# Attention and routed experts in one kernel: first four heads' q and k by rows, gates on POOL, left tokens summed in one bank

## The chip, the cores and the metric

The kernel runs on one core of one Trainium2 chip. The metric is the device time in microseconds from launch to end; the median of three runs counts. Engines are named as in the profile: PE (TensorE), PEld (its weight loads), DVE (VectorE), ACT (ScalarE), POOL (GpSimd) and SP (SyncE, which only issues DMAs).

## What is computed

Three stages follow each other: causal attention of 16 heads (2 batches of 8, 576 tokens, width 64) mixed by a gate with a retrieval from a memory matrix; a dense layer 512 to 2048 to 512 on the 1152 tokens; and a mixture of 8 experts (512 to 1024 to 512) in which each token goes to the expert of its largest logit.

```python
scores = scale * q @ k.T                       # causal mask, softmax with 1e-9
local = softmax(scores) @ v
q_p = phi(q)                                   # phi(x) = x + 1 for x > 0, else exp(x)
mem_out = (q_p @ M_prev) / (q_p @ z_prev + 1e-6)
g = 1 / (1 + exp(-beta))                       # one per head
x = g * mem_out + (1 - g) * local              # tokens x 512
h = x @ w_in                                   # 512 -> 2048
g = where(h >= 1, h, where(h <= -1, 0, (h + 1) ** 2 / 4))
x = g @ w_out
e = argmax(x @ w_gate); gate = softmax(x @ w_gate)[e]
out = gate * (relu(x @ w1[e]) @ w2[e])         # at most `capacity` tokens per expert
```

## The kernel before

**Attention.** Heads are worked in pairs (NPAIR = 8): one tile of 128 partitions holds both heads' 64 columns. The loop has nine rounds; in round r the engines work on the scores and row maxima of pair r and, interleaved, on the transposes of the probabilities, the product with v and the sum of pair r - 1. Each engine's order is written out by hand; semaphores tie them together.

q and k must lie with the head's width on the partitions. `load_blocks` brings them in four DMAs per pair and tensor, in pieces of 32 numbers (128 bytes), laid out so that one DVE instruction (`turn_q`, `turn_k`; 32x32 blocks transposed within the tile) gives qT and kT. SP issues q of pair 0 and pairs 1 of q and k first, ACT the gate input and k of pair 0. The memory `mz`, v (by rows, 256-byte pieces, three DMAs per pair: `load_tiles`) and the weights of the dense layer follow on SP.

PE first turns a dummy tile 24 times (`keep_running`). `scores(i, u)` makes the scores of pair i for query tile u (3, 2, 1, 0, and 4 for the tail of 64 rows, in which both heads share a tile through `qblk`). DVE's `row_max` adds the mask, writes the scores to `prob` and their maxima to `negmax`, which frees the bank; ACT's `exp_s` makes exponentials and row sums; DVE's `row_factor` inverts these sums (`rl`); POOL's `scale_prob` multiplies by them and by the gate; PE's `turn_prob(j, 0..6)` turns the result in the two banks `bank_pt`, from which ACT (0 to 2) and DVE (3 to 6, `copy_pt`) copy it. `memory(i)` is the product with the memory, `scale_memory` its division (`mem`), `values` and `last_values` the products with v. Before, `memory` wrote to `bank_a`, where the next pair's first scores go, so these wait for `s_mn`. The gates (`gates()`) are five small instructions on DVE.

**Dense layer and experts.** Three chunks follow chunk 0 of 288 tokens each; float32 is split in a high and a low part where precision needs it. Chunk 0 is routed first. The expert of the first token ("main") is applied to chunk 0 as a whole at the end; all tokens not handled so are "left" (at most 32 in this form, FEW; more take another path). Their token numbers, gates and experts are scattered to `few_d` in DRAM and read back as `tab_few`. The left tokens' rows of x are gathered (`x_few`, by POOL), sent through the dense layer again (`few_hidden`, `few_turned`, the product with `wout`), and through three experts: the main one and two others, whose weights (8 MB) SP loads after `tab_few` (`expert_weights`). Before, each expert k had its own result bank and its own `y_few[k]`, scaled in four instructions by DVE, and stored by POOL with an indirect DMA of 32 rows of 2 KB; rows of tokens that belong to another expert have an index out of bounds and are skipped. The rows of chunk 0 (`y_row`) are turned by PE behind the last product of the main expert and stored by three indirect DMAs.

## Time and profile before

| | us |
|---|---|
| median of 3 runs | 328.02 (325.74 to 328.11) |
| the profiled execution, its own time | 327.84 |
| its span, first to last instruction | 326.0 |
| PE busy | 306.8 (94%) |
| DVE busy | 208.6 (64%) |
| ACT, POOL busy | 143.5, 143.1 (44% each) |
| mean granted clock of PE | 0.989 |

The span lies 1.8 us under the execution's time; the rest is ahead of the first and behind the last instruction. A granted clock of 1.00 is 2.4 GHz and 0.50 is 1.2 GHz. An engine's idle time matters only where another waits for what it does next.

### The profile page before, as it was taken

The page shows a single profiled execution, that of the slowest core. Times are in us where ns is not written, and L with a number is a line of the kernel's source. Part 1 is how long each engine was busy: PE and PEld are TensorE (multiplying, and loading weights), DVE is VectorE, ACT ScalarE, POOL GpSimd, SP SyncE. Part 2 cuts the span into 40 slices and gives each one's busy share as a digit, 9 for nine tenths or more (in the row PEclk, how much of TensorE's full clock was granted, in tenths as well). Part 3 has the DMA queues.
Part 4 walks back from the last instruction along what each step waited for, and adds up shares of the span by engine and source line. Part 5 has one row for each costly group of instructions (what it writes and reads, how often), then busy time and mean ns, then how long its engine had stood idle before and what let it go on. Part 6 is the DMA issues. An engine that isn't in the chain of part 4 may idle for free.

```text
span 326.0 us, 7000 instructions
## 1 busy us (share of the span) xinstructions
PE 306.8 (94%) x2708; PEld 250.0 (77%) x2708; DVE 208.6 (64%) x547; ACT 143.5 (44%) x318; POOL 143.1 (44%) x166
## 2 busy tenths in 40 slices
PE   6779999999999999989999999999999999989990
PEld 6446666676677988858999989898998877756680
DVE  6877998999976456695866378567665623412222
ACT  1875857767865244645533343344334222002020
POOL 4255997998998100825850031603430070610302
PEclk9989999999999999999999999999999999999997
DMA  6797878871457400000002139420140191199700
GB/s 106 120 229 178 187 162 200 212 186 53 149 149 171 153 0 2 0 2 2 0 2 48 26 141 373 76 38 0 27 79 8 33 414 72 16 398 414 281 2 8
DMA packets 81955, 38.47 MB, mean 118 GB/s; under 512 B 72933, under 2 KB 72933, under 8 KB 80896
## 3 DMA queue, kind: packets, MB, share of 16 engines
q1 hardware_dynamic: 78192, 37.05, 40.5%
q0 software_dynamic: 1088, 0.64, 0.7%
q10 hardware_dynamic: 2640, 0.30, 0.6%
q8 instruction: 23, 0.38, 0.5%
q14 instruction: 12, 0.10, 0.1%
HBM read 32.67 MB, written 5.56 MB: 117 GB/s over the span
## 4 chain that ended last, share of the span: by engine, by line
PE 81%; DVE 7%; DMA 4%; SPq 3%; issue 2%; ACT 1%; POOL 0%; POOLq 0%; DVEq 0%
PE bank_a L1550 15%; PE bank_b L1550 15%; PE bank_out L1507 6%; PE bank_pt L1609 4%; PE bank_b L1609 4%; PE bank_a L1484 3%; PE bank_pt L1462 3%; PE bank_a L1449 3%; SPq L449 2%; PE bank_a L1751 2%; PE bank_out L1583 2%; PE bank_out L1504 2%; PE bank_b L1444 2%; PE bank_b L1751 2%; DMA x_few<-x_d,few_row 2%
## 5 line engine op out<-in xcount | busy, mean ns | idle before, releaser
L644 POOL TENSOR_SCALAR prob<-prob,rl,gate_loc 128x512 f32<-128x512 f32 (+3 forms) x64 | 41.2, 660 | 18.9 <-DVE rl L1063 18.9
L1550 PE MATMUL bank_a<-x_hi,win_hi 128*128 128x288 f32 x128 | 39.2, 306 | 0.0
L1550 PE MATMUL bank_b<-x_hi,win_hi 128*128 128x288 f32 x128 | 38.1, 298 | 0.0
L1550 PE MATMUL bank_a<-x_lo,win_hi 128*128 128x288 f32 x128 | 37.8, 295 | 0.0
L1550 PE MATMUL bank_b<-x_lo,win_hi 128*128 128x288 f32 x128 | 37.8, 295 | 0.0
L1550 PE MATMUL bank_a<-x_hi,win_lo 128*128 128x288 f32 x128 | 37.7, 295 | 0.0
L1550 PE MATMUL bank_b<-x_hi,win_lo 128*128 128x288 f32 x128 | 37.6, 294 | 0.0
L799 ACT ACTIVATE prob<-prob,negmax 128x512 f32<-128x512 f32 (+3 forms) x64 | 35.0, 549 | 4.3 <-DVE negmax L1013 4.3
L710 POOL DMA_INDIRECT few_d<-row,slot_l x12 | 12.7, 1057 | 49.4 <-DVE jobs_f L1278 38.1
L856 ACT ACTIVATE g_raw<-bank_a,biases 128x576 f32<-128x576 f32 x16 | 11.9, 742 | 50.8 <-DVE sq L1128 50.8
L673 POOL TENSOR_TENSOR x_lo<-xT,x_hi 128x1152 fp32r<-128x1152 f32 x4 | 11.3, 2816 | 47.5 <-ACT x_hi L812 47.5
L1134 DVE TENSOR_TENSOR g_raw<-g_raw,sq 128x576 f32<-128x576 f32 x32 | 28.9, 902 | 2.3 <-ACT sq L857 2.3
L1128 DVE TENSOR_SCALAR sq<-bank_a 128x576 f32<-128x576 f32 x16 | 12.1, 756 | 26.6 <-PE bank_a L1550 26.5
L1550 PEld LDWEIGHTS bank_a<-x_hi,win_hi 128*128 128x128 f32 x128 | 24.0, 188 | 3.5 <-issue 3.4
L724 POOL TENSOR_TENSOR wo_lo<-wout,wo_hi 128x512 fp32r<-128x512 f32 x16 | 21.2, 1329 | 12.6 <-ACT wo_hi L872 12.6
L857 ACT ACTIVATE sq<-sq,biases 128x576 f32<-128x576 f32 x32 | 24.5, 766 | 0.0
L1550 PEld LDWEIGHTS bank_b<-x_hi,win_lo 128*128 128x128 f32 x128 | 24.1, 188 | 0.0
L1550 PEld LDWEIGHTS bank_a<-x_hi,win_lo 128*128 128x128 f32 x128 | 24.1, 188 | 0.0
L1550 PEld LDWEIGHTS bank_a<-x_lo,win_hi 128*128 128x128 f32 x128 | 24.1, 188 | 0.0
L1550 PEld LDWEIGHTS bank_b<-x_lo,win_hi 128*128 128x128 f32 x128 | 24.0, 188 | 0.0
L1550 PEld LDWEIGHTS bank_b<-x_hi,win_hi 128*128 128x128 f32 x128 | 24.0, 187 | 0.0
L856 ACT ACTIVATE g_raw<-bank_b,biases 128x576 f32<-128x576 f32 x16 | 11.9, 741 | 24.4 <-DVE sq L1128 22.8
(278 smaller groups left out, 759.5 us busy)
## 6 DMA issues: line engine op xcount, KB each, us to landing
w_sb<-in_moe_w_dram SPq DMA_DIRECT2D x6, 2048.0 KB, 13.3
win_raw<-in_moe_w_in_dram SPq DMA_DIRECT2D x4, 1024.0 KB, 7.1
wout<-in_moe_w_out_dram SPq DMA_DIRECT2D x4, 1024.0 KB, 5.8
win_raw<-in_moe_w_in_dram SPq DMA_DIRECT2D x1, 4096.0 KB, 13.9
qn<-in_q_dram SPq DMA_DIRECT2D x32, 72.0 KB, 4.9
out_dram<-zero_row SPq DMA_DIRECT2D x8, 288.0 KB
x_d<-x_rows SPq DMA_DIRECT2D x32, 72.0 KB, 2.0
v_sb<-in_v_dram SPq DMA_DIRECT2D x16, 128.0 KB, 2.5
```

The source lines that it names most:

```text
L644: pool.tensor_scalar(prob[u][:, h, :], prob[u][:, h, :], rl[:, c:c + 1], gate_loc[:, 2 * j + h:2 * j + h + 1], ALU.mult, ALU.mult).then_in ...
L710: pool.indirect_dma_start(out=few_d[:, :], out_offset=bass.IndirectOffsetOnAxis(ap=slot_l[:, r:r + 1], axis=0), in_=row[:, r, :], in_offse ...
L724: pool.tensor_tensor(wo_lo[:, f % WSLOTS, :], wout[:, f, :], wo_hi[:, f % WSLOTS, :], ALU.subtract).then_inc(s_wol, 1)
L799: last = act.activation(p, p, ACT.Exp, scale=-1.0, bias=negmax[:, c:c + 1], accum_out=rsum[:, c:c + 1])
L856: act.activation(g_raw[:, 2 * d:2 * d + 2, :], h_bank(d), ACT.Relu, bias=biases[:, 1:2]).then_inc(s_re, 1)
L857: act.activation(sq[d % 2][:, :, :], sq[d % 2][:, :, :], ACT.Square, scale=0.5, bias=biases[:, 0:1]).then_inc(s_sq, 1)
L1128: dve.tensor_scalar(sq[d % 2][:, :, :], h_bank(d), -1.0, 1.0, ALU.max, ALU.min).then_inc(s_c, 1)
L1134: dve.tensor_tensor(g_raw[:, two, :], g_raw[:, two, :], sq[d % 2][:, :, :], ALU.add).then_inc(s_g, 1)
L1507: last = pe.matmul(bank_t[part, c * P:NFULL * P], v_sb[j % 2][:, c, h, :], probT[:, h, c * KSTEP + c * P:c * KSTEP + NFULL * P], start=Fal ...
L1550: last = pe.matmul(h_bank(d)[:, t, :], w[:, m, f:f + P], x[c % 2][:, m, :], start=(m == 0 and n == 0), stop=(m == KT - 1 and n == 2))
L1609: last = pe.matmul(y_bank[m], w[:, f % WSLOTS, part], x, start=(f == 0 and n == 0), stop=(f == FT - 1 and n == 2))
L1751: last = pe.matmul(e_bank(f)[:, 0:SLOTS], w1_sb[0][:, m, f * P:f * P + P], x2T[:, m, :], start=(m == 0), stop=(m == DT - 1))
```

## The change

Ahead of the loop, q and k of pairs 0 and 1 come by rows through `load_tiles` (`q_rows`, `k_rows`): k of both pairs on ACT's queue, ahead of all else there, the gate input and q of pair 0 first on SP, q of pair 1 behind the memory. PE turns each in five transposes (`turn_rows`), DVE copies the result from the bank to qT or kT. Pairs 2 to 7 are loaded and turned as before; `load_q(3)` and `load_k(3)` lose a wait. The dummies are 10 instead of 24. The gates are made on POOL, but for the reciprocal. The product with the memory of pair 0 goes to `bank_out`. DVE's and ACT's order in rounds 0 and 1 is written anew.

At the end the table of left tokens is read four times, once for each group of 32 partitions; SP waits for the gathered rows (`s_fx`) before it issues the two other experts' weights; the turning of chunk 0's rows moves behind the product with `wout`; each expert's hidden values are multiplied by the token's gate if it is the token's expert, else by 0 (`few_gate`, in `few_relu`); the second products of all three experts add up in `bank_o`; one copy and one indirect store of 128 pieces of 512 bytes follow.

```diff
-            load_q(0)
-            load_q(1)
-            load_k(1)
+            sp.dma_start(gate_in[:, :].rearrange("p (b h) -> p b h", b=B),
+                         beta.rearrange("(a c h) -> a c h", a=1, c=1).broadcast_to([P, B, H])).then_inc(s_beta, 16)
+            load_tiles(sp, q_rows[0], q3[0:2, :, :], s_qrow[0])
             sp.wait_ge(s_zero, 1)
             load_memory()
+            load_tiles(sp, q_rows[1], q3[2:4, :, :], s_qrow[1])
...
-            sp.dma_start(tab_few[:, :], few_d[:, :]).then_inc(s_tabf, 16)
+            for g in range(GROUPS):
+                sp.dma_start(tab_few[FEW * g:FEW * (g + 1), :], few_d[:, :]).then_inc(s_tabf if g == 0 else s_tabg, 16)
+            sp.wait_ge(s_fx, 16)
             sp.wait_ge(s_job, 1)
...
+            pool.wait_ge(s_gates, 1)
+            pool.tensor_scalar(gate_inv[:, :], gate_mem[:, :], 1.0, None, ALU.add).then_inc(s_gates, 1)
             tail_block(0)
+            gates()
...
-            for k in range(OTHERS + 1):
-                pool.wait_ge(s_kye, GROUPS * (k + 1))
-                to_out(y_few[k][:, :], few_id[:, k:k + 1]).then_inc(s_out, 16)
+            pool.wait_ge(s_kye, 1)
+            pool.wait_ge(s_fid, 7)
+            pool.indirect_dma_start(out=pieces[:, :], out_offset=bass.IndirectOffsetOnAxis(ap=few_id[:, 0:1], axis=0),
+                                    in_=y_few[:, :], in_offset=None, bounds_check=GROUPS * N - 1, oob_is_err=False).then_inc(s_out, 16)
...
-            load_blocks(act, kn[0], k3[0:2, :, :], s_k[0])
+            for n in range(2):
+                load_tiles(act, k_rows[n], k3[2 * n:2 * n + 2, :, :], s_krow[n])
...
-                    for g in range(NPA):
-                        copy_pt(r - 1, g)
+                    copy_pt(r - 1, 0)
+                    copy_pt(r - 1, 1)
+                    if r == 1:
+                        exp_s(0, 4)
...
+                    if r == 1:
+                        below_zero(1)
+                        exp_q(1)
...
                 act.wait_ge(s_kh, k + 1)
-                act.activation(h_few[k][:, :], k_banks[0][k][:, 0:F_PART], ACT.Relu).then_inc(s_khe, 1)
+                act.wait_ge(s_fid, 6)
+                act.activation(h_few[k][:, :], k_banks[0][k][:, 0:F_PART], ACT.Relu, scale=few_gate[:, k:k + 1]).then_inc(s_khe, 1)
...
+            def copy_q(n):
+
+                dve.wait_ge(s_qt, n + 1)
+                if n == 0:
+                    dve.tensor_copy(qT[0][:, :], bank_b[:, 0:S]).then_inc(s_qe, 1)
+                else:
+                    dve.tensor_copy(qT[1][:, 0:NFULL * P], bank_pt[0][:, :])
+                    dve.tensor_copy(qT[1][:, NFULL * P:S], bank_pt[1][:, 0:TAIL]).then_inc(s_qe, 1)
+
+            def copy_k(n):
+
+                dve.wait_ge(s_kt, n + 1)
+                dve.tensor_copy(kT[n][:, :], (bank_out, bank_a)[n][:, 0:S]).then_inc(s_ke, 1)
 
...
+            copy_k(0)
+            copy_q(0)
+            row_max(0, 3)
+            row_max(0, 2)
+            phi(0)
             gates()
-            turn_q(0)
-            turn_k(0)
-            phi(0)
+            row_max(0, 1)
+            row_max(0, 0)
+            row_factor(0, 0)
+            copy_q(1)
+            copy_k(1)
             dve.wait_ge(s_tail, 3)
-            for r in range(NPAIR + 1):
+            row_max(0, 4)
+            scale_memory(0)
...
                 if r < NPAIR:
                     row_max(r, 3)
-                if r > 0:
-                    copy_pt(j, 3)
+                if r == 1:
+                    row_factor(0, 1)
+                copy_pt(j, 3)
                 if r < NPAIR:
                     row_max(r, 2)
-                if r > 0:
-                    copy_pt(j, 4)
-                    copy_pt(j, 5)
+                if r == 1:
+                    turn_q(2)
+                copy_pt(j, 4)
+                copy_pt(j, 5)
                 if r < NPAIR:
                     row_max(r, 1)
                     row_max(r, 0)
                     row_factor(r, 0)
-                if r == 0:
-                    turn_q(1)
-                    turn_k(1)
-                if r > 0:
-                    copy_pt(j, 6)
-                if r == 0:
-                    scale_memory(0)
+                if r == 1:
+                    phi(1)
+                    turn_k(2)
+                copy_pt(j, 6)
                 if r < NPAIR:
                     row_max(r, 4)
                 if r < NPAIR - 1:
                     phi(r + 1)
...
-            rows_out(0, lambda r: main_gate[:, r:r + 1])
-
             dve.wait_ge(s_f2, 1)
             dve.tensor_copy(x2_few[:, :], f_bank[2][:, 0:P]).then_inc(s_f2e, 1)
+            dve.wait_ge(s_er, 1)
+            dve.tensor_scalar(y_row[0][:, :], row_banks[0][0:ST, :], main_gate[:, 0:1], None, ALU.mult).then_inc(s_ere, 1)
             dve.wait_ge(s_f2, 2)
             dve.tensor_copy(x2_fewT[:, :, :], f_bank[3][:, 0:P].rearrange("p (m w) -> p m w", w=FEW)).then_inc(s_f2e, 1)
-            for k in range(OTHERS + 1):
-                dve.wait_ge(s_ky, k + 1)
-                for g in range(GROUPS):
-                    dve.tensor_scalar(y_few[k][:, DM_PART * g:DM_PART * (g + 1)],
-                                      k_banks[2][k][FEW * g:FEW * (g + 1), 0:DM_PART],
-                                      tab_few[:, 0:1], None, ALU.mult).then_inc(s_kye, 1)
+            for r in range(1, slot_tiles):
+                dve.wait_ge(s_er, r + 1)
+                dve.tensor_scalar(y_row[r][:, :], row_banks[r][0:ST, :], main_gate[:, r:r + 1], None, ALU.mult).then_inc(s_ere, 1)
+            dve.wait_ge(s_ky, 1)
+            dve.tensor_copy(y_few[:, :], bank_o[:, 0:DM_PART]).then_inc(s_kye, 1)
...
+            def turn_rows(dst, src, tiles):
+
+                for t in tiles:
+                    at = t * P if len(tiles) > 1 else 0
+                    last = pe.transpose(dst[:, at:at + rows[t]], src[0:rows[t], t, :, :].rearrange("p h d -> p (h d)"),
+                                        ident[0:rows[t], 0:rows[t]])
+                return last
+
+            def turn_q(n):
+
+                pe.wait_ge(s_qrow[n], 48)
+                if n == 0:
+                    turn_rows(bank_b, q_rows[0], range(NT)).then_inc(s_qt, 1)
+                else:
+                    turn_rows(bank_pt[0], q_rows[1], range(NFULL))
+                    turn_rows(bank_pt[1], q_rows[1], (NFULL,)).then_inc(s_qt, 1)
+
+            def turn_k(n):
+
+                pe.wait_ge(s_krow[n], 48)
+                if n == 1:
+                    pe.wait_ge(s_mx, NMX - 1)
+                turn_rows((bank_out, bank_a)[n], k_rows[n], range(NT)).then_inc(s_kt, 1)
+
             def turn_prob(j, g):
...
+                if j == 0 and g == 0:
+                    pe.wait_ge(s_qe, 2)
...
                 pe.wait_ge(s_phi, i + 1)
                 if i == 0:
                     pe.wait_ge(s_z, 64)
-                pe.wait_ge(s_mx, NMX * i + 8)
+                else:
+                    pe.wait_ge(s_mx, NMX * i + 8)
...
-                for _ in range(n):
-                    pe.transpose(bank_pt[0][:, 0:P], ident[:, :], ident[:, :])
-
-            keep_running(24)
+                for i in range(n):
+                    at = (NT - 1) * STRIDE + i % 2 * P
+                    pe.transpose(bank_out[:, at:at + P], ident[:, :], ident[:, :])
+
+            keep_running(10)
+            turn_k(0)
+            turn_q(0)
...
                     memory(r)
+                if r == 0:
+                    turn_q(1)
+                    turn_k(1)
                 if r > 0:
                     last_values(j)
...
             last.then_inc(s_f2, 1)
+            expert_rows(0)
             pe.wait_ge(s_f2e, 1)
             pe.transpose(f_bank[3][:, 0:P], x2_few[:, :], ident[:, :]).then_inc(s_f2, 1)
             pe.wait_ge(s_f2e, 2)
-            pe.wait_ge(s_ere, slot_tiles)
...
+                if k < 2:
+                    pe.wait_ge(s_ere, k + 1)
...
+                if k == 0:
+                    pe.wait_ge(s_ere, slot_tiles)
                 for f in range(ET):
                     for g in range(GROUPS):
-                        last = pe.matmul(k_banks[2][k][FEW * g:FEW * (g + 1), 0:DM_PART],
+                        last = pe.matmul(bank_o[FEW * g:FEW * (g + 1), 0:DM_PART],
                                          h_fewT[k][:, f % 2, FEW * (f // 2):FEW * (f // 2 + 1)],
-                                         w2_sb[k][:, f, DM_PART * g:DM_PART * (g + 1)], start=(f == 0), stop=(f == ET - 1))
-                last.then_inc(s_ky, 1)
+                                         w2_sb[k][:, f, DM_PART * g:DM_PART * (g + 1)],
+                                         start=(k == 0 and f == 0), stop=(k == OTHERS and f == ET - 1))
+                if k == OTHERS:
+                    last.then_inc(s_ky, 1)
```

The first order is DVE's, in rounds 0 and the start of 1, before the change (ISA is the row maximum and its read-out; prob_85 and prob_84 are `prob` of query tiles 3 and 2, qT_74 and kT_75 pair 1's, qT_72 and kT_73 pair 0's and then pair 2's).

```order
L1061 TENSOR_SCALAR rl<-rsum 128x4
L1063 RECIPROCAL rl<-rl 128x4
L993 STREAM_TRANSPOSE qT_74<-qn_77 128x576
L1000 STREAM_TRANSPOSE kT_75<-kn_79 128x576
L1042 SCALAR_TENSOR_TENSOR nrm<-bank_a,gate_inv 128x10
L1046 RECIPROCAL nrm<-nrm 128x10
L1048 TENSOR_TENSOR mem_90<-bank_a,nrm 128x640
L1013 ISA prob_tail,negmax<-bank_b,tailmask 128x576
L1013 ISA negmax 128x1
L1054 SCALAR_TENSOR_TENSOR qpT_81<-qT_74,qpT_81 128x576
L1061 TENSOR_SCALAR rl<-rsum 128x5
L1063 RECIPROCAL rl<-rl 128x5
```

The same place on DVE after the change, from the factor of pair 0 to the second factor:

```order
L1104 TENSOR_SCALAR rl<-rsum 128x4
L1106 RECIPROCAL rl<-rl 128x4
L1023 COPY qT_74<-bank_pt 128x512
L1024 COPY qT_74<-bank_pt 128x64
L1029 COPY kT_75<-bank_a 128x576
L1056 ISA prob_tail,negmax<-bank_b,tailmask 128x576
L1056 ISA negmax 128x1
L1085 SCALAR_TENSOR_TENSOR nrm<-bank_out,gate_inv 128x10
L1089 RECIPROCAL nrm<-nrm 128x10
L1091 TENSOR_TENSOR mem_90<-bank_out,nrm 128x640
L1056 ISA prob_85,negmax<-bank_a,maskw 128x512
```

Two more maxima (prob_85 again) follow there before the second factor (rl, 128x5), which stood ahead of the round's first maximum before; phi of pair 1 has left this place, and the turns of pair 2's q and k stand further on.

On PE at the end, before the change (x2T and hT are the main expert's, w_sb_155 to 160 weights of the three experts):

```order
L1810 MATMUL bank_a<-ident,g_few 128x128 x4
L1767 MATMUL bank_pt<-ident,yT 96x128 x8
L1767 MATMUL bank_out<-ident,yT 96x128 x4
L1833 MATMUL bank_b<-wout,g_fewT 32x128 x64
L1838 MATMUL bank_b<-ident,x_few 128x128
L1847 MATMUL bank_pt<-w_sb_155,x_fewT 32x256 x16
```

and after it:

```order
L1905 MATMUL bank_a<-ident,g_few 128x128 x4
L1928 MATMUL bank_b<-wout,g_fewT 32x128 x64
L1862 MATMUL bank_pt<-ident,yT 96x128 x8
L1862 MATMUL bank_out<-ident,yT 96x128 x4
L1934 MATMUL bank_b<-ident,x_few 128x128
L1944 MATMUL bank_pt<-w_sb_162,x_fewT 32x256 x16
```

The twelve transposes of chunk 0's rows now stand between the product with wout and the turn of its result.

## Rows read from the trace of the kernel before

**Rows 1.** Windows: length, busy us (instructions) per engine, PEclk, DMA share, GB/s.

```profile
15.61:31.60 15.99, 13.82 (x98) 9.42 (x97) 12.18 (x39) 10.15 (x27) 9.88 (x14) 0.89 0.82 187
31.60:43.61 12.01, 11.97 (x101) 8.10 (x97) 11.57 (x34) 8.53 (x24) 10.61 (x11) 1.00 0.95 233
```

**Rows 2.** Timeline, 0 to 16 us: start, length, engine, line, out<-in, [idle].

```profile
2.03 5.38 PE L1664 MATMUL bank_pt<-ident 128*128 128x128 f32 x24 [2.03 <-POOL ident L609]
...
8.93 1.13 PE L1449 MATMUL bank_a<-kT,qT 64*128 64x512 f32 x4 [1.52 <-DVE kT L1000]
...
10.37 0.69 DVE L1013 CUSTOM_DVE_ANT_0 prob<-bank_a,maskw 128x512 f32<-128x512 f32 x1
...
12.69 1.12 PE L1444 MATMUL bank_b<-kT,qblk 128*128 128x512 f32 x2
```

**Rows 3.** DMA issues, 0:10 and 15:18 us: KB each, median us to landing.

```profile
qn<-in_q_dram SPq DMA_DIRECT2D x8, 72.0 KB, 4.1
...
gate_in<-in_beta_dram ACTq DMA_DIRECT2D x1, 8.0 KB, 4.5
...
v_sb<-in_v_dram SPq DMA_DIRECT2D x2, 128.0 KB, 2.5
```

**Rows 4.** PE groups by shape, 2:7.5 and 22:25 us: busy us, mean ns.

```profile
L1664 PE MATMUL bank_pt<-ident 128*128 128x128 f32 x24 | 5.4, 423 | 2.0 <-POOL ident L609 2.0
...
L1466 PE MATMUL bank_pt<-ident,prob 128*128 128x128 f32 x4 | 1.1, 434 | 0.0
```

**Rows 5.** Timeline, rounds 1 and 2 (15 to 37 us).

```profile
15.72 0.17 DVE L1042 SCALAR_TENSOR_TENSOR nrm<-bank_a,gate_inv 128x10 f32<-128x10 f32 x1 [0.16 <-PE bank_a L1484]
...
17.59 0.08 DVE L1013 DVE_READ_ACCUMULATOR2_ANT negmax<- 128x1 f32 x1
...
19.11 1.96 POOL L644 TENSOR_SCALAR prob<-prob,rl,gate_loc 128x256 f32<-128x256 f32 x4 [1.94 <-DVE rl L1063]
...
21.04 0.83 POOL L647 TENSOR_SCALAR prob_tail<-prob_tail,rl,gate_tail 128x576 f32<-128x576 f32 x1
...
21.69 1.65 PE L1449 MATMUL bank_a<-kT,qT 64*128 64x256 f32 x8 [1.54 <-DVE negmax L1013]
...
35.24 0.92 PE L1449 MATMUL bank_a<-kT,qT 64*128 64x256 f32 x8
...
36.79 0.69 DVE L1029 COPY probT<-bank_pt 128x512 f32<-128x512 f32 x1
```

**Rows 6.** Timeline, the end (291 to 322 us).

```profile
291.58 0.43 PE L1793 MATMUL bank_out<-ident,x_few 32*128 32x32 f32 x4 [1.23 <-DMA x_few<-x_d,few_row]
...
300.57 0.60 ACT L928 ACTIVATE g_fewT<-bank_a 128x512 f32<-128x512 f32 x1 [2.46 <-PE bank_a L1810]
...
302.09 3.70 PE L1833 MATMUL bank_b<-wout,g_fewT 128*32 128x128 f32 x128
...
305.86 0.29 DVE L1397 COPY x_few<-bank_b 128x128 f32<-128x128 f32 x1 [2.47 <-PE bank_b L1833]
...
306.92 3.66 PE L1847 MATMUL bank_pt<-w_sb,x_fewT 128*32 128x256 f32 x64 [0.38 <-DVE x_fewT L1399]
...
318.75 1.47 DVE L1403 TENSOR_SCALAR y_few<-bank_pt,tab_few 32x128 f32<-32x128 f32 x4 [0.27 <-PE bank_pt L1864]
...
321.02 0.87 POOL L744 DMA_INDIRECT out_dram<-y_few,few_id  x1 [0.87 <-DVE y_few L1403]
```

**Rows 7.** DMA issues, 280 to 326 us: median us to landing.

```profile
few_d<-row,slot_l POOLq DMA_INDIRECT x1, 2.0
...
x_few<-x_d,few_row POOLq DMA_INDIRECT x1, 5.9
```

**Rows 8.** Tile w_sb, first transfer to the other experts: issue ns, start.

```profile
L533 SPq DMA_DIRECT2D w_sb<-in_moe_w_dram x1: 653/653/653, 283.0 to 283.0; - x1
```

**Rows 9.** Window in which the weight transfers end.

```profile
306.00:308.00 2.00, 1.41 (x21) 0.81 (x25) 0.44 (x2) 0.00 (x0) 0.30 (x1) 1.00 0.73 264
```

**Rows 10.** The page's part 5, scatters of 96 indices: busy us, mean ns.

```profile
L710 POOL DMA_INDIRECT few_d<-row,slot_l x12 | 12.7, 1057 | 49.4 <-DVE jobs_f L1278 38.1
```

More of the change, by code:

```diff
@@ L124, in build_program @@
         mem = [sb(f"mem{p}", [P, NT, 2, D], F32)[0] for p in range(2)]
+        q_rows = [sb(f"q_rows{p}", [P, NT, 2, D], F32, at=xT_at + 4 * NT * P * p)[0] for p in range(2)]
+        k_rows = [sb(f"k_rows{p}", [P, NT, 2, D], F32, at=xT_at + 4 * NT * P * (2 + p))[0] for p in range(2)]
+        assert 16 * NT * P <= 4 * NPAIR * S
         maskw, _, _ = sb("maskw", [P, NFULL * P], F32)
@@ L258, in build_program @@
         s_k = [sem(f"s_k{p}") for p in range(2)]
+        s_qrow = [sem(f"s_qrow{p}") for p in range(2)]
+        s_krow = [sem(f"s_krow{p}") for p in range(2)]
+        s_qt = sem("s_qt")
+        s_kt = sem("s_kt")
         s_z = sem("s_z")
@@ L456, in _ @@
         def _(sp):
[L458 to L462 removed]
             def load_q(n):
[L466 removed]
+                if n > 3:
                     sp.wait_ge(s_qe, n - 1)
@@ L740, in _ @@
                                     bounds_check=N - 1, oob_is_err=False).then_inc(s_fx, 16)
+            pieces = out.rearrange("n (g c) -> (n g) c", g=GROUPS)
             def to_out(rows_of, ids):
@@ L1904, in work @@
                 expert(n + 1, nothing, nothing, nothing)
+                expert_rows(n + 1)
             jobs_of(pe, work)
```

123 lines of the change are left out of this document (68 added, 55 removed).

## The prediction

> **What bounds the kernel now.** I began with the windows by round. Their bounds are the first matmuls of the rounds. In a full round of the attention loop [rows 1] PE is busy 11.97 of 12.01 us, DVE 11.57. So from the third round on nothing but work on PE sets the time, and what is gained or lost before 31.60 us arrives at the end in full. Round 1 took 15.99 us for the same matmuls: 2.17 us of idle PE, and a granted clock of 0.89.
>
> Second, the timeline of the start [rows 2]. PE turns its dummy tile 24 times (2.03 to about 7.4 us) and then waits for q and k; scores of pair 0 start at 8.93, the first row maximum at 10.37. I call the latter R. From R to the third round (31.60) are 21.2 us.
>
> Third, the groups by shape [rows 4]. A 128x128 transpose lasts 423 ns in the first 7.5 us, 434 in 22 to 25 us, the one stretch with a granted clock of 0.50 (1.2 GHz), which is where the mean of 0.89 comes from; all else is at 1.00 (2.4 GHz). The dummies therefore ran at the lower level, whatever the clock column shows before its first change; The scores at 8.93 took 1.13 us for 1024 columns, where 768 took 0.92 at 35.24 and 1.65 in the slow stretch (21.69) [rows 2, 5]: the clock rose while or just after the dummies ran.
>
> Last, the end [rows 6]: one chain through PE, with small waits for a gather, for copies, and a last copy and store.
>
> **The start.** *Landing.* In the first microseconds size hardly matters: 72 KB of q in 128-byte pieces land 4.1 us after issue, the 8 KB gate input 4.5 us; later 128 KB of v in 256-byte pieces, the new form of q and k, need 2.5 [rows 3]. So the first tiles by rows need between 2.5 and 4.5; I take 3.8, near the cold rows, a little less as the pieces are halved. k is now first on ACT's queue, three DMAs of about 0.5 us from 0.78: the last is issued at 1.85 and lands at 5.65. q stands behind the gate input on SP: 2.25, so 6.05.
>
> The Trainium skill ("DMA: Bandwidth & Descriptors", anatomy of one DMA) puts most of a small DMA's time in a fixed part of about 2.0 us, plus bytes over 436 GB/s. By it, as an estimate, k and q would land at 4.0 and 4.5 and the kernel be some 1.6 us faster than my sum; the cold rows here are twice as long, and I go by them.
>
> *Turning.* Only 10 dummies are left, until about 4.2, so PE sits idle until 5.65 and I expect the lower clock. At 24 in 5.38 us a transpose starts every 0.215 us and the last lasts 0.42 [rows 2, 4]: five are 1.3 us. k is turned by 6.9, q from 6.75 to 8.0. The copy from PSUM of 128x512 took 0.69 [rows 5], of 128x576 then about 0.75. q is in place at 8.8, scores start at 8.85 instead of 8.93. At the lower clock the first four records need 1.13 x 1.8 = 2.05 (1.8: 1.65 against 0.92 [rows 5]). R = 8.85 + 2.05 + 0.3 = 11.2, or **+0.8 us**. Gates cost DVE one reciprocal instead of five small instructions; the rest lies on idle POOL. SP has seven issues here instead of twelve, so memory, v and weights come earlier, for which nobody waited long.
>
> **Rounds 0 and 1.** From R, with PE at the upper clock again: four row maxima 2.3 (10.37 to 12.69), tail scores and memory 2.8 (12.69 to 15.61, less a wait) [rows 1, 2], five transposes of q at the upper clock 0.75 (half the spacing), two copies 0.85. Only then can the first weights be turned, since q's turn uses their bank: R + 6.7, where before it was R + 5.2. DVE runs in parallel: maxima, phi and reciprocal, two small maxima, factor, about 5.2, then waits 0.5 for PE's turn.
>
> In round 1 DVE has k's copy 0.75, tail maximum and memory scaling 1.95 (15.72 to 17.67, [rows 5]), then the two big maxima 1.3: R + 10.7. PE comes to that point 3.64 after its first transposes (31.60 to 35.24, [rows 1, 5]), at R + 10.3, and waits 0.4, where before it waited 1.54 behind the two stream transposes. But row_factor(0, 1) now comes behind those maxima, and POOL's four scalings (1.96) and the tail's (0.83, [rows 5]) behind it. It starts at R + 11.1; the two larger end at R + 12.2, the rest at R + 13.9. PE, done with 0.92 of scores at R + 11.6, waits 0.6, then turns for 0.6 and waits 1.15. So the third round begins at R + 6.7 + 12.0 + 2.2 = R + 20.9, against R + 21.2: **-0.3 us**. What the edit wins at the maxima it gives back at POOL; the other part of the gain is that I count no stretch of lower clock here.
>
> **The end.** Gather: it is issued at 285.7 as before (291.6 less 5.9), landed 5.9 us later beside 2 MB transfers, while a scatter of the same queue on idle DMA takes 2.0 [rows 7]. Bounds 2.0 and 5.9; I take 2.7, as queue and form are the scatter's. PE's wait of 1.23 [rows 6] goes: **-1.15**. SP now waits for the landing (about 288.4) and, with a register load, issues the 8 MB of weights at 289, not 283.0 [rows 8]. They ended at about 307.4 [rows 9], so now at 313.5, and the third of the four equal transfers 6 us before. The third expert's first product, its user, began 3.66 after 306.92 and now 1.0 earlier, at 309.6; its second product began 1.8 before 318.7, now at 315.9 [rows 6]. Hidden, with 2 us to spare. Three more 0.4 KB loads ahead of it, and the wider table's small DVE steps, lie in DVE's waits between copies.
>
> Order: before, from the copy of g_fewT (300.57) to the first weights product (306.92) were 6.35 us [rows 6]. Now: copy 0.60, 128 products 3.7, twelve transposes 1.5 (they lay between 300.6 and 302.09), one transpose 0.3, copy 0.3, about 0.1 of handing over: 6.5, **+0.15**. The copy of x2_few (0.29) is hidden behind the twelve, the copy of g_fewT no longer is. Row stores go out 3 us later and end long before the last.
>
> Sum over experts in one bank: the products are the same. Last copies 1.47 become one of 128x128, 0.29 [rows 6]: **-1.15**. The last store has 128 indices for 32; an issue cost POOL 0.87 us with 32 [rows 6] and 1.06 with 96 [rows 10]: at most 0.2 between them, which I leave to the range.
>
> **Sum.** 0.8 - 0.3 - 1.15 + 0.15 - 1.15 = -1.65 us. The profiled execution took 327.84 (span 326.0), the median of the runs is 328.02; 326.3 for the median.
>
> **Rivals.** *The clock is up when pair 0 is turned.* The dummies before needed until 7.4 without visible rise, and now there are fewer; but the rise may hang on more than them. Then transposes are 0.7 each, q in place at 7.8, scores 1.13: R = 9.25, 1.95 earlier than my sum: 324.4. The Trainium skill ("TensorE: Matmul & The Clock Gate", the HAM clock gate) says that the clock starts low, rises only after sustained work, and at a moment that differs from run to run; the trace agrees that the dummies ran low.
>
> *The clock falls again in round 1.* Before it did after waits of 1.54 and less (0.50 in 22 to 25). Now PE waits 2.2 us in 3.5. Cost: a mean clock of 0.89 over 15.99 us [rows 1] is 3.5 us at the lower level, whose work takes half of that at the upper; with the short waits in it about 1.5 us lost: 327.8, no change.
>
> *The gather lands late.* If its 5.9 us were its own and not the neighbours', SP would issue the weights 9.2 us later: the third quarter at 310.8 against 310.6 wanted, the wait of 1.15 back, the last quarter 316.6 against 317.0. About 327.6; it costs more only if the landing is later than 292.
>
> *The lower clock lasts through round 0 and into round 1* (slower side). The path R to R + 6.7 holds 3.5 us of PE work, the next 2.8 before the first wait; at half rate that is 6.3 us more, of which DVE's work and the waits absorb about 1.8, so 4.5: 330.8. It decides if tail scores of pair 0 (R + 2.3) still take 2 us.
>
> *The rows land like v's, 2.5 us after issue* [rows 3]: all of the start is 1.3 us earlier, 325.0.
>
> **Chances.** My forecast 0.40, clock up early 0.20, clock falls again 0.22, gather late 0.07, long lower clock 0.06, landing like v's 0.05. About 1% is what a measurement can tell: below 324.7 faster, above 331.3 slower. Faster: half of the second case and a part of the first, 0.25. Slower 0.04. The landing's bounds (2.5, 4.5) move the forecast by -1.3 and +0.7. The range takes them with the clock early and falling: 323.8 to 329.0.
>
> **What would show it.** Transposes of k_rows from 5.6 us at about 420 ns; scores of pair 0 at 8.8, first maximum at 11.2; third round at 32; PE's waits in round 1 on prob from POOL instead of negmax; x_few landed by 288.5 with no wait at its transposes; the last weights landed before 314; one copy of 0.3 us ahead of the last store. The forecast is wrong if q lands after 7, if the first transposes take 280 ns, or if few_first waits for w_sb.

## The result, and the profile after

| | before | after |
|---|---|---|
| median of the comparison | 327.02 us (8 runs) | 329.82 us (8 runs, 329.15 to 330.85) |
| ratio after / before | | 1.0093 (1.0061 to 1.0124) |
| the profiled execution, its span | 327.84, 326.0 | 329.83, 327.9 |
| PE, DVE busy | 306.8, 208.6 | 308.8, 206.8 |
| mean granted clock | 0.989 | 0.995 |

The forecast was 326.3 in a range of 323.8 to 329.0; the time lies above the range. The change costs 0.9%.

Cut the two spans at the same two places of the program, the first transpose of the third round and the first matmul of the main expert's second product (31.60 and 278.20 before, 35.89 and 282.25 after):

| stretch | before | after | difference |
|---|---|---|---|
| start to third round | 31.60 | 35.89 | +4.3 |
| third round to main expert's second product | 246.6 | 246.4 | -0.2 |
| from there to the end of the span | 47.8 | 45.7 | -2.15 |

So the end gave what was forecast (-2.15), the loop and the dense layer next to nothing (0.2), and the start lost 4.3 where +0.5 was forecast. The start, from PE's and DVE's timeline of the kernel after (start, length, instruction group; in brackets how long the engine had been idle and for what):

```profile
8.62 1.41 PE L1517 MATMUL bank_out<-ident,k_rows 128*128 128x128 f32 x5 [4.19 <-DMA k_rows<-in_k_dram]
9.96 1.41 PE L1517 MATMUL bank_b<-ident,q_rows 128*128 128x128 f32 x5
12.22 2.08 PE L1508 MATMUL bank_a<-kT,qT 64*128 64x512 f32 x4 [0.85 <-DVE qT L1021]
14.09 1.49 PE L1508 MATMUL bank_b<-kT,qT 64*128 64x384 f32 x4
14.35 0.69 DVE L1056 CUSTOM_DVE_ANT_0 prob<-bank_a,maskw 128x512 f32<-128x512 f32 x1 [2.18 <-PE bank_a L1508]
...
15.71 1.65 PE L1508 MATMUL bank_a<-kT,qT 64*128 64x256 f32 x8
...
25.50 0.93 PE L1508 MATMUL bank_a<-kT,qT 64*128 64x256 f32 x8 [0.20 <-DVE negmax L1056]
27.09 0.63 PE L1551 MATMUL bank_pt<-ident,prob 128*128 128x128 f32 x4 [0.67 <-POOL prob L659]
28.76 0.41 PE L1555 MATMUL bank_pt<-ident,prob 128*128 128x128 f32 x2 [1.04 <-POOL prob_tail L662]
...
35.89 1.10 PE L1547 MATMUL bank_pt<-ident,prob 128*128 128x128 f32 x8
```

The first row is the loss: PE waits for k's rows until 8.62, where I had 5.65. The next ones show the lower clock: scores in 2.08 as forecast (1.13 in [rows 2]), and in 1.65 at 15.71, the length of the slow stretch in [rows 5]. The first row maximum starts at 14.35 (10.37 in [rows 2]). In round 1 the wait of 1.54 on negmax [rows 5] is 0.20 now, and two waits on POOL have come, which the prediction had as 0.6 and 1.15.

Why k was late is to be seen in the windows of one microsecond of the kernel after (bounds, length, busy time and count of PE, PEld, DVE, ACT, POOL, granted clock, mean busy share of the DMA engines, GB/s):

```profile
3.00:4.00 1.00, 1.00 (x6) 1.00 (x5) 0.97 (x2) 0.00 (x0) 0.94 (x6) 1.00 0.29 57
4.00:5.00 1.00, 0.43 (x3) 0.03 (x1) 0.79 (x1) 0.00 (x0) 0.74 (x5) 1.00 0.90 199
5.00:6.00 1.00, 0.00 (x0) 0.00 (x0) 0.00 (x0) 0.22 (x1) 0.00 (x0) 1.00 1.24 273
6.00:7.00 1.00, 0.00 (x0) 0.00 (x0) 0.00 (x0) 1.00 (x1) 0.00 (x0) 1.00 1.38 205
7.00:8.00 1.00, 0.00 (x0) 0.00 (x0) 0.00 (x0) 0.28 (x2) 0.28 (x1) 1.00 1.44 179
```

q and k of one pair are 590 KB. Until 3 us hardly anything moves (4 KB), then 57, 199, 273 and 205 KB: by 7 us 738 KB, more than pair 0 needs. But k of pair 1 (ACT's queue, issued from 2.64) and the memory (SP's, from 3.11) are among them, and the rate falls to 179 GB/s while the DMA engines' share still rises. The last piece of pair 0 comes about 8.6.

The end, from the timeline of the kernel after:

```profile
289.80 0.95 POOL L767 DMA_INDIRECT x_few<-x_d,few_row  x1 [1.33 <-DVE few_row L1430]
...
292.98 0.41 SPq L546 DMA_DIRECT2D w_sb<-in_moe_w_dram  x1
...
294.50 0.43 PE L1888 MATMUL bank_out<-ident,x_few 32*128 32x32 f32 x4
...
304.14 3.70 PE L1928 MATMUL bank_b<-wout,g_fewT 128*32 128x128 f32 x128 [0.69 <-ACT g_fewT L964]
...
321.64 0.29 DVE L1464 COPY y_few<-bank_out 128x128 f32<-128x128 f32 x1 [10.61 <-PE bank_out L1963]
322.74 1.00 POOL L783 DMA_INDIRECT out_dram<-y_few,few_id  x1 [9.32 <-DVE y_few L1464]
```

PE's wait of 1.23 at the gathered rows [rows 6] is gone, the last copy takes 0.29 where four took 1.47, and SP's later issue of the weights (292.98) makes nobody wait.

### The profile page after: what moved, and what is told of

Read it like the earlier page. It is cut to its first block, busy times and chain, and to the rows that moved or that the text cites. A ratio compares the mean times of both kernels' runs of the same rounds, so it can differ in the third digit from the quotient of the medians.

```text
span 327.9 us, 7012 instructions
## 1 busy us (share of the span) xinstructions
PE 308.8 (94%) x2714; PEld 249.6 (76%) x2714; DVE 206.8 (63%) x539; ACT 143.7 (44%) x318; POOL 142.2 (43%) x168
## 3 DMA queue, kind: packets, MB, share of 16 engines
q0 software_dynamic: 1024, 0.64, 0.7%
## 4 chain that ended last, share of the span: by engine, by line
PE 85%; DVE 7%; issue 2%; DMA 2%; POOL 2%; ACTq 0%; ACT 0%; POOLq 0%
PE bank_a L1636 14%; PE bank_b L1636 14%; PE bank_out L1593 6%; PE bank_a L1508 4%; PE bank_pt L1695 4%; PE bank_pt L1547 4%; PE bank_b L1695 4%; PE bank_a L1570 3%; PE bank_b L1843 2%; PE bank_b L1852 2%; PE bank_a L1843 2%; PE bank_a L1852 2%; DVE g_raw L1185 2%; PE bank_out L1669 2%; DMA k_rows<-in_k_dram 2%
## 5 line engine op out<-in xcount | busy, mean ns | idle before, releaser
L1185 DVE TENSOR_TENSOR g_raw<-g_raw,sq 128x576 f32<-128x576 f32 x32 | 31.3, 979 | 2.4 <-ACT sq L893 2.4
L688 POOL TENSOR_TENSOR x_lo<-xT,x_hi 128x1152 fp32r<-128x1152 f32 x4 | 10.6, 2658 | 47.5 <-ACT x_hi L844 47.5
```

What stands on the lines that cost most here:

```text
L1185: dve.tensor_tensor(g_raw[:, two, :], g_raw[:, two, :], sq[d % 2][:, :, :], ALU.add).then_inc(s_g, 1)
```

## The experiments

All times are medians, each with its ratio to the kernel before run beside it. They were taken in three sets, each on a chip of its own: e1 to e4, e5 to e8, e9 to e12. The kernel before itself had a median of 327.86 beside each of the first two sets and of 326.74 beside the third, since its times fall in two groups, near 326.0 (mean granted clock 0.995) and near 328.1 (0.985). So between sets only the ratios compare, and profiles by their stretches.

| kernel | median | ratio to before | first scores, length | third round from |
|---|---|---|---|---|
| before (its profile) | | 1 | 8.93, 1.13 | 31.60 |
| after | 329.82 | 1.0093 (1.0061 to 1.0124) | 12.22, 2.08 | 35.89 |
| e1_end_only | 324.54 | 0.9912 (0.9876 to 0.9947) | 8.88, 1.69 | 32.20 |
| e2_start_only | 331.05 | 1.0105 (1.0076 to 1.0134) | 11.74, 2.08 | 35.43 |
| e3_hold_loads | 328.46 | 1.0040 (1.0019 to 1.0062) | 11.08, 2.08 | 34.08 |
| e4_30_dummies | 327.38 | 0.9998 (0.9971 to 1.0024) | 11.19, 1.13 | 34.77 |
| e5_hold_30 | 326.41 | 0.9981 (0.9953 to 1.0009) | 10.67, 1.13 | 32.68 |
| e6_end_no_wait | 327.22 | 0.9981 (0.9947 to 1.0015) | | |
| e7_end_30_dummies | 325.22 | 0.9926 (0.9894 to 0.9958) | 8.85, 1.13 | 30.04 |
| e8_wide_rows | 331.62 | 1.0128 (1.0059 to 1.0197) | 13.74, 2.08 | |
| e9_hold_22 | 326.31 | 0.9979 (0.9950 to 1.0008) | 9.85, 1.13 | 31.86 |
| e10_hold_22_early | 324.66 | 0.9926 (0.9896 to 0.9956) | 9.83, 1.13 | 30.61 |
| e11_mixed_start | 326.97 | 0.9984 (0.9954 to 1.0014) | 9.00, 1.13 | 35.03 |
| e12_mixed_early | 324.86 | 0.9927 (0.9899 to 0.9956) | 9.01, 1.13 | 29.79 |

The last two columns are from one execution each. The profiles of e4 (328.91) and e11 (329.18) are of the slowest executions of these kernels, with a mean granted clock of 0.83 and 0.81 from 25 to about 34 us, and that of e1 had the lower clock in part of its first scores; their third rounds are late by that.

**The two parts alone.** The change was cut in two: e1_end_only is the kernel before with every edit behind the dense layer, e2_start_only the kernel before with every edit ahead of it.

> The kernel before with only the end's part of the change (gather ahead of the weights, sum in one bank, one store). Theory (the loss lies all in the start: third round 4.3 us later, end 2.4 us shorter): from the first product of the main expert's second matrix to the end of the span 45.7 us instead of 48.0, ratio to the kernel before 0.993, third round at 31.6 as before. Rival (the end gains only because the start shifted something): ratio 0.998 to 1.002.

> The kernel before with only the start's part (rows, turns by PE, gates on POOL, new order). Theory: third round at 35.9, ratio 1.013 to 1.016 (4.3 us, less where the kernel before had its slow stretch in round 1). Rival (the parts work on each other): third round elsewhere than in the changed kernel by more than 0.5 us.

The end alone gains 0.9%, the start alone loses 1.0%. That also shows that the end's gain does not depend on the start. The 48.0 in the first expectation was counted from a weight load and should be 47.8; e1 has 45.9, and its third round came at 32.20 and not at 31.6, with first scores of 1.69. e2's third round (35.43) is within 0.5 of the kernel after's, but its ratio of 1.0105 is below the 1.013 to 1.016 expected.

**The neighbours of the first loads.** e3_hold_loads lets nothing be issued behind pair 0 until it has landed:

```diff
             load_tiles(sp, q_rows[0], q3[0:2, :, :], s_qrow[0])
             sp.wait_ge(s_zero, 1)
+            sp.wait_ge(s_krow[0], 48)
+            sp.wait_ge(s_qrow[0], 48)
             load_memory()
...
-            for n in range(2):
-                load_tiles(act, k_rows[n], k3[2 * n:2 * n + 2, :, :], s_krow[n])
+            load_tiles(act, k_rows[0], k3[0:2, :, :], s_krow[0])
+            act.wait_ge(s_krow[0], 48)
+            act.wait_ge(s_qrow[0], 48)
+            load_tiles(act, k_rows[1], k3[2:4, :, :], s_krow[1])
```

> The changed kernel, but k of pair 1 (ACT) and the memory, with all behind it (SP), are issued only when q and k of pair 0 have landed. Theory (what is issued right behind shares the DMA engines with pair 0's tiles): k and q land at about 6.3 instead of 8.6 and 8.8, third round 2 us earlier if the memory does not come late, 327.8. Rival (the row form itself, 256-byte pieces and the tail's DMA, is slow): they land at 8 or later and the kernel is 1 to 2 us slower than the changed one, since everything behind comes later.

PE's timeline of e3_hold_loads:

```profile
7.47 1.41 PE L1521 MATMUL bank_out<-ident,k_rows 128*128 128x128 f32 x5 [3.04 <-DMA k_rows<-in_k_dram]
```

Its windows of one microsecond:

```profile
3.00:4.00 1.00, 1.00 (x6) 1.00 (x5) 0.97 (x2) 0.00 (x0) 0.94 (x6) 1.00 0.22 41
4.00:5.00 1.00, 0.43 (x3) 0.03 (x1) 0.80 (x1) 0.00 (x0) 0.74 (x5) 1.00 0.83 180
5.00:6.00 1.00, 0.00 (x0) 0.00 (x0) 0.00 (x0) 0.00 (x0) 0.00 (x0) 1.00 1.14 255
6.00:7.00 1.00, 0.00 (x0) 0.00 (x0) 0.00 (x0) 0.00 (x0) 0.00 (x0) 1.00 0.58 116
```

41 + 180 + 255 + 116 = 592 KB: pair 0 to within its rounding. With the DMA engines to itself it still lands only at 7.4, not at the 6.3 that the theory had: hardly anything moves before 3 us, and 590 KB then take some 4 us. The neighbours cost 1.15 us between these two executions (8.62 to 7.47). k's turn began at 8.13 in e2 and at 8.69 in e4, which have the neighbours, and at 7.36 and 7.33 in e9 and e10, which have not, so 0.7 to 1.4 is what the profiles bear out. The rest of my error, 5.65 to 7.4, is the landing without neighbours. The third round came 1.8 us earlier (34.08), more than the landing alone gives, because the clock also rose sooner: the scores that took 1.65 at 15.71 took 0.92 here at 14.57.

**The size of the pieces.** e8_wide_rows, on the held-back form, gives each partition four neighbouring tokens, so that pieces are 1024 bytes:

```diff
-                eng.dma_start(dst[:, 0:NFULL, h, :], tiles_of(src, h)).then_inc(done, 16)
+                eng.dma_start(full_part(dst)[:, NFULL * D * h:NFULL * D * (h + 1)],
+                              src[h:h + 1, 0:NFULL * P, :].rearrange("a (p t) d -> p (a t d)", t=NFULL)).then_inc(done, 16)
```

> The held-back form (k and q of pair 0 alone in the first 7 us, 10 dummies), but each partition takes four neighbouring tokens of a head, so that the two large DMAs of each tensor move pieces of 1024 bytes instead of 256. DVE has four copies of 64x256 for one of 128x512 to put them in order, for q and k each, which costs some 0.5 to 1 us after the landing. Theory (with no neighbours it is the number of pieces, 590 KB in 256-byte ones, that takes from 3.5 to 7 us; the landing is bound by the rings' rate): k lands 1 us or more before 7.4, its first transpose at 6.4 or earlier. Rival (a fixed latency of the first transfers): still at 7.3 to 7.5.

PE's and DVE's timeline of e8_wide_rows, then its windows:

```profile
6.94 1.41 PE L1543 MATMUL bank_out<-ident,k_rows 128*128 128x128 f32 x5 [2.51 <-DMA k_rows<-in_k_dram]
...
8.39 2.46 DVE L1036 COPY kT<-bank_out 64x256 f32<-64x256 f32 x4 [3.59 <-PE bank_out L1543]
```

```profile
4.00:5.00 1.00, 0.43 (x3) 0.03 (x1) 0.80 (x1) 0.00 (x0) 0.74 (x5) 1.00 0.71 228
5.00:6.00 1.00, 0.00 (x0) 0.00 (x0) 0.00 (x0) 0.00 (x0) 0.00 (x0) 1.00 0.76 235
```

k came 0.53 us earlier, half of what the theory wanted: neither expectation holds. The engines' share falls (1.14 to 0.76 in 5 to 6 us) at much the same rate, so with large pieces it seems to be no longer the engines' share that limits. What is left is some 5 us from the issue of the last of k's three DMAs (1.8) to its use; that this is the start-up of the first transfers is argued, not shown. The Trainium skill ("DMA: Bandwidth & Descriptors", Specifications) asks for transfers of 512 bytes or more for full rate; here that was worth half a microsecond. The whole kernel lost, since DVE's eight strided copies took 4.9 us, 0.61 each, where two of 128x576 had taken 1.5, far more than I had allowed for.

**The clock.** e4_30_dummies changes one number, `keep_running(10)` to `keep_running(30)`; e5_hold_30 has this and the held-back loads; e9_hold_22 has 22.

> The changed kernel with 30 dummy transposes instead of 10, so that PE works until about 8.6 us. Clock theory (PE idle ahead of pair 0 leaves its ten transposes, first scores and the second group of scores at 1.2 GHz): transposes of k_rows at 280 ns, five in 0.75 instead of 1.41 us, first scores 1.13 instead of 2.08, first row maximum 1.9 to 2.2 us earlier, 327.8. Rival (the clock does not depend on the dummies here): same durations, no gain; or, if the dummies outlast the landing, 0.3 us lost.

> The changed kernel with both edits at once: the loads behind pair 0 are held back until it has landed, and 30 dummies run instead of 10. Theory (the start loses its time twice, once to neighbours in the DMA rings, 8.62 against 7.47 us at the first transpose of k, and once to the lower clock, five transposes in 1.41 against 0.86 us and first scores in 2.08 against 1.13): the two add up. Held loads alone took 1.4 us off the changed kernel's median (329.8 to 328.5), dummies alone 2.4 (327.4), so together 326.0; k turned from 7.5 in 0.86, first scores at about 10.0 in 1.13, first row maximum at 11.3. Rival (the gain at the start is given back in round 1, where the profiled run with 30 dummies had a mean clock of 0.83 in 25 to 34.8 us): first scores at 10.0 just the same, but rounds 1 to 2 no earlier than 34.8 and a median of 327.3.

> The held-back form with 22 dummies. With 30 the dummies ended at about 8.2 in the profiled run and so kept PE from k, which lands at about 7.3. Theory (landing and clock are the whole of the start's loss): with 22 the dummies end at 6.8 or less, k is turned from 7.4 at the upper clock (five in 0.86 us), first scores at 9.9, 0.8 us before the 10.67 of 30 dummies; median 325.6 against 326.4. Rival (with 22 and a pause before k's turn PE is not at the upper clock): five transposes in 1.1 to 1.4 us, first scores in 1.7 to 2.1, median 327 or more.

With 30 dummies the transposes of k last 0.86 us for five instead of 1.41 and the first scores 1.13 instead of 2.08: the clock is up, and the time falls by 2.4 us. Held loads and dummies add up for the most part (3.4 of 3.8 us in the medians, 1.1% of 1.5% in the ratios; 326.0 expected, 326.41 measured). In e5's profile the dummies reached to 8.2 and were themselves what k's turn waited for; with 22 it starts at 7.36, and scores and third round come 0.8 us earlier, as the theory said. The median moved only by 0.1 (325.6 was expected), in another set and with 12 runs of each that scatter over 2 us; the ratios are 0.9981 and 0.9979. PE's and DVE's timeline of e9_hold_22:

```profile
2.04 4.36 PE L1755 MATMUL bank_out<-ident 128*128 128x128 f32 x22 [2.04 <-POOL ident L626]
7.36 0.86 PE L1521 MATMUL bank_out<-ident,k_rows 128*128 128x128 f32 x5 [0.96 <-DMA k_rows<-in_k_dram]
8.14 0.86 PE L1521 MATMUL bank_b<-ident,q_rows 128*128 128x128 f32 x5
9.85 1.13 PE L1512 MATMUL bank_a<-kT,qT 64*128 64x512 f32 x4 [0.85 <-DVE qT L1025]
...
11.03 0.69 DVE L1060 CUSTOM_DVE_ANT_0 prob<-bank_a,maskw 128x512 f32<-128x512 f32 x1 [1.23 <-PE bank_a L1512]
...
23.06 0.63 PE L1555 MATMUL bank_pt<-ident,prob 128*128 128x128 f32 x4 [0.67 <-POOL prob L661]
24.73 0.41 PE L1559 MATMUL bank_pt<-ident,prob 128*128 128x128 f32 x2 [1.04 <-POOL prob_tail L664]
...
31.86 1.09 PE L1551 MATMUL bank_pt<-ident,prob 128*128 128x128 f32 x8
```

PE sat idle for almost 1 us ahead of k and kept the upper clock. (After 2.14 us, in e1, the first scores took 1.69, in part at the lower one; after 1.60, in e12, they took 1.13.)

**The gather.** e6_end_no_wait is e1_end_only less SP's `sp.wait_ge(s_fx, 16)`; the 2 MB loads go out beside the gather again.

> The kernel before with the end part of the change, less one line: SP doesn't wait for the gathered rows before it issues the two other experts' weights. Theory (the gather's 5.9 us were due to the 2 MB transfers issued beside it): with them back, x_few needs more than 5 us again instead of 2.4, PE waits about 1 us at its transposes, and the time is 325.7, 1.2 above the 324.5 of the whole end part. Rival (the gather was slow for another reason, and the wait is worth nothing): landing near 2.4, no wait, 324.5.

```profile
284.71 0.95 POOL L744 DMA_INDIRECT x_few<-x_d,few_row  x1 [1.60 <-DVE few_row L1389]
...
290.45 0.43 PE L1814 MATMUL bank_out<-ident,x_few 32*128 32x32 f32 x4 [1.25 <-DMA x_few<-x_d,few_row]
```

These rows of its timeline are those of before [rows 6]: the landing takes 5.7 us instead of 2.3, and the wait of 1.25 is back. The theory holds in the place and the size: from the first matmul of the main expert's second product to the end of the span e6 has 47.2 us and e1 45.9, where 1.2 more was expected. The medians (+2.7 us) are of two sets and too scattered to weigh more than their sign.

**Round 1.** e10_hold_22_early makes one more change of order: the second row factor of pair 0, on which POOL's `prob` and `prob_tail` hang, comes ahead of the maxima of pair 1.

```diff
             scale_memory(0)
+            row_factor(0, 1)
             for r in range(1, NPAIR + 1):
...
-                if r == 1:
-                    row_factor(0, 1)
```

and ACT's `exp_s(0, 4)` ahead of its copies.

> The kernel of e9_hold_22 with one change of order in round 1: ACT makes the exponentials of pair 0's tail ahead of its copies of probT, and DVE makes the second row factor of pair 0 ahead of the row maxima of pair 1, not behind the first two. Theory (PE's waits of 0.67 and 1.05 us on POOL's prob and prob_tail in round 1 hang on this factor alone): both waits shrink to under 0.3 together, the third round begins 1.4 us earlier after the first row maximum, and the median falls by 1.0 to 1.5 us. Rival (DVE's maxima or ACT's copies then come late instead, as every engine is near full in round 1): the waits move to negmax or probT, the median falls by less than 0.5 us.

PE's and DVE's timeline of e10_hold_22_early:

```profile
11.01 0.69 DVE L1060 CUSTOM_DVE_ANT_0 prob<-bank_a,maskw 128x512 f32<-128x512 f32 x1 [1.23 <-PE bank_a L1511]
...
21.77 0.92 PE L1511 MATMUL bank_a<-kT,qT 64*128 64x256 f32 x8 [0.32 <-DVE negmax L1060]
22.63 0.66 PE L1554 MATMUL bank_pt<-ident,prob 128*128 128x128 f32 x4
23.49 0.41 PE L1558 MATMUL bank_pt<-ident,prob 128*128 128x128 f32 x2 [0.20 <-POOL prob_tail L664]
...
30.61 1.09 PE L1550 MATMUL bank_pt<-ident,prob 128*128 128x128 f32 x8
```

The waits of 0.67 and 1.04 are 0 and 0.20, one on negmax grew from 0.20 to 0.32, the third round starts 1.25 us earlier and the median falls by 1.65. So the place of one pair of small instructions on DVE, with ACT's exponentials that feed it, held back round 1.

**Only pair 1 by rows.** e11_mixed_start takes pair 0's loading and turning from the kernel before (blocks, DVE, 24 dummies) and leaves the rest as changed; e12_mixed_early adds the early factor.

> The changed kernel, but pair 0's q and k come and are turned as in the kernel before (32x32 blocks on DVE, 24 dummies), and only pair 1 comes by rows and is turned by PE; memory behind them on SP; the end part as changed. Theory (what costs time is pair 0 alone: PE's turning and the copy lie in the path ahead of the first scores, 3.6 us from landing to scores even when nothing disturbs the landing, where DVE's two turns take 1.5; for pair 1 the same exchange takes work off DVE): first scores at 8.9 as before, third round at 31 or less, median at or under the 324.5 of the end part alone, some 323.5. Rival (the new order of round 1 is itself the loss): third round after 32.2 and median over 325.5.

> The kernel of e11_mixed_start with the early second row factor of e10_hold_22_early. Theory (the two waits on POOL hang on that factor): another 1.0 to 1.5 us off, some 322.3. Rival (waits move elsewhere): within 0.5 us of e11_mixed_start.

e11's first scores start at 9.00 as said, but both signs of the rival came out: a median over 325.5 (326.97) and a third round after 32.2 (35.03). The 35.03 can't be read as the cost of the order, since the profiled execution is its slowest, with a granted clock of 0.63 in 8 to 16 us and 0.81 in 25 to 34. But the same order took 20.83 from R, the first row maximum, to the third round in e5 and e9 alike, so with the clock up e11's would start at about 31.0 (an estimate: its R of 10.16 and 20.83). Its lowest time, 325.57, is 1.7 above the lowest of e1_end_only (323.91). e12 is 2.1 below e11 in the median, more than the 1.0 to 1.5 expected, which puts e11's loss on the order of round 1, as the rival had it, and there on the late factor. But 324.86 is above the 322.3 that I had hoped for and, by the ratios (0.9927, 0.9912), level with the end part alone.

**Thirty dummies on the kernel before.** e7_end_30_dummies asks what the two groups of times hang on.

> The kernel before with the end part of the change and 30 dummies instead of 24. Theory (the times of the kernel before and of the end part fall in two groups 2 us apart because in one of them the clock is still low at the first scores or falls again in rounds 0 and 1; a longer run of dummies brings PE to the scores at the upper clock each time): all times near the lower group, 323.9, first scores 1.13 us. Rival (the two groups come from something later, such as the waits of round 1, on which dummies at the start have no hold): both groups remain, median near 324.5.

Both groups remained (six runs from 324.06 to 324.89, six from 325.55 to 326.12): more dummies are not the remedy, and what sends the clock down in some executions of rounds 0 and 1 stays open. But its profile is one of an execution with the clock up throughout, and gives the measure that I lacked, below.

## Why the prediction was wrong, step by step

The spans grew by 1.9 where -1.65 was forecast. Of these 3.55 us the first row maximum (R, at 14.35 for 11.2) has 3.15, nearly all of it the late landing (2.97); rounds 0 and 1 have 0.64 (21.54 for 20.9); the loop and the dense layer give back 0.24; the end none.

**Landing (the step that failed).** "The first tiles by rows need between 2.5 and 4.5; I take 3.8": k at 5.65, q at 6.05. Measured in the kernel after: 8.6. I took the median landing of small cold DMAs as a property of each DMA, wrote that "size hardly matters", and let three DMAs of a tensor land as if alone. Fourteen DMAs had been issued by 7.5 us, and what fits both profiles is their sum: hardly anything before 3 us, then about 590 KB ahead of the second tile's landing, at 180 to 255 GB/s (e3: 7.4), plus what else is issued in that time (after: 8.6). The row that would have told it was there: before, DVE's turn of q waited for the same bytes until 7.34 (a row of the timeline of the kernel before that I had not used):

```profile
7.34 0.78 DVE L993 STREAM_TRANSPOSE qT<-qn 128x576 f32<-128x576 f32 x1 [0.77 <-DMA qn<-in_q_dram]
```

With nothing behind pair 0 (e3) the new form is in at much the same time, 7.4. That the two agree is in part chance: before, q and k of pair 1 were issued behind pair 0 too, and all pieces were of 128 bytes. Even alone the rows needed 4.8 to 5.5 us from issue to landing (e3), above the upper bound of 4.5. The rule of the Trainium skill ("DMA: Bandwidth & Descriptors", anatomy of one DMA) would have put the landing at 4.0 and was further off still; that section is on single DMAs issued by GpSimd, and k and q were issued by ACT and SP.

**Lower clock at the turning.** Right: five transposes 1.41 (1.3 forecast), scores 2.08 (2.05). Wrong in how long it lasted: I had the upper clock from the first row maximum on, it came only at about 17, as the scores at 15.71 show, and R to the third round was 21.54 instead of 20.9. With the clock up (e9) it is 31.86 - 11.03 = 20.83, the forecast to 0.1. That the longer idle time ahead of the late landing (4.19 us, 3.04 in e3, where the clock was up by 14.57) is the cause fits, but is not shown.

**"-0.3" in rounds 0 and 1.** The 20.9 was right, the 21.2 it was set against was not that of the same clock. The profile of before had the slow stretch in round 1; with the clock up (e7, which has the same start) it is shorter, as this timeline of e7_end_30_dummies shows:

```profile
10.18 0.68 DVE L1024 CUSTOM_DVE_ANT_0 prob<-bank_a,maskw 128x512 f32<-128x512 f32 x1
...
21.67 0.93 PE L1468 MATMUL bank_a<-kT,qT 64*128 64x256 f32 x8 [1.54 <-DVE negmax L1024]
...
30.04 1.09 PE L1481 MATMUL bank_pt<-ident,prob 128*128 128x128 f32 x8
```

R to the third round is 30.04 - 10.18 = 19.86, with the wait of 1.54 still in it. So the new order of rounds 0 and 1 costs 1.0 us and does not save 0.3. I had counted the clock's recovery as part of the edit's gain. Its causes I had named rightly: the waits on POOL at 0.67 and 1.04 (0.6 and 1.15 forecast), which e10 all but removes; its R to the third round is 30.61 - 11.01 = 19.60, and e12's 29.79 - 10.18 = 19.61. So with the early factor the new order is 0.26 shorter than that of before: the 0.3 that I forecast was there to be had, but not in the order that I wrote. The 20.83 is that of e5 and e9, the 19.86 of one execution.

**The end.** -2.15, as forecast, though two of its parts are off by 0.2 and cancel. The gather lands in 2.4 us (2.7 forecast), the wait is gone, the last copy is 0.29, the weights are in time. e6 shows that SP's wait is the cause. From the copy of g_fewT (303.49) to the first weights product (309.78) are 6.29, where 6.5 was forecast. From the issue of the last store to the end of the span are 5.16, where it was 4.98: the 0.2 that I had left to the range.

**The rivals.** None of the five happened. The slower side was there as a lower clock that lasts (330.8, chance 0.06), and the test named for it, tail scores of 2 us, did not come out: they took 1.22. A landing later than 4.5 us after issue was named only among the signs ("wrong if q lands after 7") and had neither a price nor a chance. It should have been the first rival.

**What remains of the start part when mended.** With the loads held and the clock up, e9 still starts its third round 1.8 us after e7 (31.86, 30.04), and by the ratios it ends 0.7% above the end part alone, as PE's turning and two copies take 2.5 us from k's landing to the scores (7.36 to 9.85) where DVE's two turns took 1.6 (7.34 to 8.93), and round 1 the rest. The best version is the kernel before with the end part alone: 324.54, 0.9% under before and, by the ratios, 1.8% under the kernel after; e10_hold_22_early, e12_mixed_early and e7_end_30_dummies are no different within their intervals. In its profile e12, in which only pair 1 comes by rows, starts the third round 0.25 us before e7 (29.79, 30.04), which is too little to tell in the times.

## What to carry to other kernels

At the start of a kernel add up the bytes that all queues have in flight before the first tile is complete, and divide by the rate that the windows of one microsecond show; the landing time of single small DMAs says nothing on when a set of them is in. Issue only what the first step needs until it has landed (0.5% here, e3 against the kernel after), and keep PE at work until just then (0.9%, e4). And before a stretch is compared with a forecast for it, look whether its clock was up: here 1.4 of the yardstick's 21.2 us were the clock's (21.23 in the profile of before, 19.86 in e7's).
